# Second product of layer 2 by Strassen's scheme, with weight sums kept in DRAM

### What is the reference?

```python
# q, k, v: [4, 8, 576, 64], in chunks of 64
scores = scale * np.matmul(q_c, k_c.transpose(0, 1, 2, 4, 3))
attn = softmax(scores)
x = (attn @ v_c)                        # -> x: [2304, 512]
...
h = x @ moe_w_in                        # [512, 2048]
x = (h * np.tanh(softplus(h))) @ moe_w_out
...
h = x @ moe2_w_in                       # layer 2
g = np.where(h >= 1, h, np.where(h <= -1, 0.0, (h + 1) ** 2 / 4.0))
return g @ moe2_w_out
```

### What does the change do?

The second product also becomes seven products on sums and differences of blocks. A batch is 128 tokens of each of two tiles with four chunks of hidden features (two pairs); there are 36 batches of 42 matmuls. The four activation blocks of a batch are read from `g_scratch` by four transfers, VectorE makes four sums (`four_sums`), and the seven operands are split. Sums of both weights are made during tiles 1 to 4 of layer 1 (`make_sums`), stored in `sums`, and read back already summed. The results are put together by `copy_s1` and `empty_out`. During the last groups of the first product VectorE already makes the sums of the first two batches, and the clip of one half of the gate moves to ScalarE (a ReLU), with the minimum taken in `gate_of_p`. The last-but-one split of the first weights (`rest_of_a`) moves behind the last activations of layer 1. Buffers for gated results go from three to two each.

```diff
@@ SyncE
+            def load_for_sums(r):
...
+                sp.dma_start(at[:, HALF:3 * HALF], w2_in[2 * p]).then_inc(done, 16)
...
+            def store_sums(r):
+                sp.wait_ge(sums_made, 4 * (r + 1))
+                sp.dma_start(sums[r], pair_raw(r)).then_inc(sums_out[r % 2], 16)
             def load_pair(p):
...
+                sp.dma_start(pair_raw(p), sums[p]).then_inc(pair_in[p % 2], 16)
...
+            def load_g(b):
...
+                else:
+                    sp.wait_ge(g2_split, b - 3)
...
+                for k, (twin, e) in enumerate(((1, 0), (0, 0), (0, 1), (1, 1))):
+                    to = g_raw[g_slot(b)][:, HALF * k:HALF * k + HALF].rearrange("p (j n) -> p j n", j=2)
+                    g = g_scratch[2 * U + twin, 2 * q:2 * q + 2, :, e, P * i:P * i + P]
+                    sp.dma_start(to, g.rearrange("j p n -> p j n")).then_inc(g_in[g_slot(b)], 16)
@@ TensorE
-            def out_product(T, s):
...
+            def out_part(b, i, k, bank, start, free=None):
+
+                t, q = divmod(b, FPAIRS // 2)
+                for j in range(2):
+                    if t == 0:
+                        pe.wait_ge(wo_split, 2 * q + j + 1)
+                    gh, gl = g_op(b, i, j)
+                    wh, wl = (w[:, HALF * k:HALF * k + HALF] for w in a_slot(2 * q + j))
+                    first, last = start and q == 0 and j == 0, q == FPAIRS // 2 - 1 and j == 1
+                    pe.matmul(bank, gh, wh, start=first, stop=False, skip_group_check=True)
+                    pe.matmul(bank, gh, wl, start=False, stop=False, skip_group_check=True)
+                    mm = pe.matmul(bank, gl, wh, start=False, stop=last, skip_group_check=True)
+                return mm
+
+            def batch(b):
+
+                t, q = divmod(b, FPAIRS // 2)
+                y1, y26, y57, y34 = (ps[:, k, :].rearrange("p (h n) -> p h n", h=2) for k in Y_BANKS[t % 2])
+                pe.wait_ge(g2_split, b + 1)
+                if q == 0 and t == 0:
+                    pe.wait_ge(c12_made, GROUPS - 1)
+                if q == 0 and t == 1:
+                    pe.wait_ge(gate_p, GROUPS)
...
+                out_part(b, A11, B11, y1[:, 0, :], True).then_inc(part_done, 1)
...
+                out_part(b, A12, B21, y26[:, 0, :], True)
+                out_part(b, S2, T2, y26[:, 1, :], False).then_inc(part_done, 1)
...
+                out_part(b, S1, T1, y57[:, 0, :], True)
+                out_part(b, S3, T3, y57[:, 1, :], False).then_inc(part_done, 1)
+                if q == 0 and t == 0:
+                    pe.wait_ge(c12_made, GROUPS)
...
+                out_part(b, S4, B22, y34[:, 0, :], True)
+                out_part(b, A22, T4, y34[:, 1, :], False).then_inc(part_done, 1)
@@ ScalarE
             def square_of_p(n):
...
+                    act.activation(gp_sb[n % 2], ab_banks(n), ACT.Relu, bias=half[:, 0:1], scale=0.5).then_inc(relu_p, 1)
+                    act.wait_ge(relu_p, n - LATE + 1)
+                    act.activation(gp_sb[n % 2], gp_sb[n % 2], ACT.Square).then_inc(square_p, 1)
...
+            def round_g2(b):
+
+                act.wait_ge(gs_made, 4 * (b + 1))
...
+                else:
+                    act.wait_ge(part_done, 4 * (b - 2))
...
+                    act.copy(g_ops(b)[0], g_raw[g_slot(b)]).then_inc(g2_hi_made, 1)
@@ VectorE
+            def four_sums(at, made, done):
+
+                a21, a11, a12, a22, s1, s2, s4 = (at[:, HALF * i:HALF * i + HALF] for i in range(OPS))
+                dve.tensor_tensor(s1, a21, a22, ALU.add).then_inc(made, 1)
+                dve.tensor_tensor(a21, a11, a21, ALU.subtract).then_inc(made, 1)
+                dve.wait_ge(made, done + 1)
+                dve.tensor_tensor(s2, s1, a11, ALU.subtract).then_inc(made, 1)
+                dve.wait_ge(made, done + 3)
+                dve.tensor_tensor(s4, a12, s2, ALU.subtract).then_inc(made, 1)
...
+            def make_gs(b):
+
+                dve.wait_ge(g_in[g_slot(b)], 64 * g_fills(b))
+                four_sums(g_raw[g_slot(b)], gs_made, 4 * b)
+
+            def rest_of_g2(b):
...
+                    dve.tensor_tensor(lo, at, hi.bitcast(F32), ALU.subtract).then_inc(g2_split, 1)
+
+            def empty_out(t):
...
+                dve.tensor_tensor(e[:, 0:5:4, :], s1_sb[:, None, :].broadcast_to([P, 2, HALF]), y26,
+                                  ALU.add).then_inc(e_made, 1)
...
+                dve.tensor_tensor(e[:, 1:3, :], e[:, 5:7, :], y34, ALU.add).then_inc(e_made, 1)
 
             def group(n):
...
+                if GROUPS - 5 < n < GROUPS - 2:
+                    make_gs(n - (GROUPS - 4))
...
-                    if last and s + 1 in A_STEPS:
-                        make_s(A_STEPS.index(s + 1))
-                    if last and s in A_STEPS:
+                    if 0 < T < TILES - 1 and s in SUM_STEPS:
+                        make_sums(len(SUM_STEPS) * (T - 1) + SUM_STEPS.index(s))
+                    if last and s in A_STEPS and s < CHUNKS - 1:
                         rest_of_a(A_STEPS.index(s))
...
             rest_of_g(TILES - 1, CHUNKS - 1)
+            rest_of_a(FPAIRS - 2)
             rest_of_xx(0, "B21")
...
-            rest_of_g2(0)
             rest_of_g2(1)
-            clip_of_p(GROUPS - 1)
             make_c12(GROUPS - 1)
+            rest_of_w_out(FPAIRS - 2)
+            make_gs(2)
+            gate_of_s(GROUPS - 2)
+            rest_of_g2(2)
+            make_gs(3)
+            rest_of_w_out(FPAIRS - 1)
+            rest_of_g2(3)
             clip_of_s(GROUPS - 1)
+            make_gs(4)
             gate_of_p(GROUPS - 1)
+            rest_of_g2(4)
+            make_gs(5)
             gate_of_s(GROUPS - 1)
...
+            for b in range(5, BATCHES):
+                if b + 1 < BATCHES:
+                    make_gs(b + 1)
+                rest_of_g2(b)
+                if b % 4 == 1:
+                    empty_out(b // 4 - 1)
+            empty_out(TWINS * SUB - 1)
```

More of the change, by code:

```diff
@@ L63 @@
 OPS = 7
-A11, A12, A22, S1, S2, S3, S4 = range(OPS)
+S3, A11, A12, A22, S1, S2, S4 = range(OPS)
+T3, B11, B21, B22, T1, T2, T4 = range(OPS)
+SUM_STEPS = (2, 4, 8, 12)
 X_ORDER = ("T1", "B11", "B21", "T2", "T3", "T4", "B22")
@@ L70, with attention_then_two_ffns @@
 A_STEPS = (4, 6, 8, 9, 11, 13, 15)
-Y_BANKS = ((1, 6, 7), (4, 2, 3))
+Y_BANKS = ((1, 6, 7, 0), (2, 3, 4, 5))
+LATE = GROUPS - FPAIRS
+BATCHES = TWINS * SUB * FPAIRS // 2
+G_TAIL = 6
 Place = namedtuple("Place", "q k v prob pt ps row")
-def attention_then_two_ffns(nc, q_blocks, k_blocks, v_blocks, w1_in, w1_out, w2_in, w2_out, scratch, g_scratch, out):
+def attention_then_two_ffns(nc, q_blocks, k_blocks, v_blocks, w1_in, w1_out, w2_in, w2_out, scratch, g_scratch, sums, out):
     with ExitStack() as ctx:
@@ L94, in attention_then_two_ffns @@
         TW = 2 * TOK
-        raw = sb("raw", [P, 5 * TW + TOK])
+        raw = sb("raw", [P, 16 * TW + TOK])
         w_raw = raw[:, 0:RAW * 2 * D].rearrange("p (j n) -> p j n", j=RAW)
[L98 to L104, removed]
+        xg_hi = sb("xg_hi", [P, 2 * XT + TW], F32R)
+        xg_lo = sb("xg_lo", [P, 2 * XT + TW], F32R)
+        x_hi, x_lo = xg_hi[:, 0:2 * XT], xg_lo[:, 0:2 * XT]
+        g_hi, g_lo = (a[:, 2 * XT:2 * XT + TW].rearrange("p (b n) -> p b n", b=2) for a in (xg_hi, xg_lo))
+        gate_sb = raw[:, 3584:6656]
         h_sb = gate_sb[:, 0:TW].rearrange("p (b n) -> p b n", b=2)
-        y_sb = sb("y_sb", [P, XT])
-        att_in = sb("att_in", [P, 3 * D])
-        prob_pt = sb("prob_pt", [P, 2 * D])
+        att_in = raw[:, 6656:8192]
+        prob_pt = raw[:, 8192:9216]
         prob, pt = prob_pt[:, 0:D], prob_pt[:, D:2 * D]
-        spare = sb("spare", [P, TW])
-        ident, idle = spare[:, 0:P], spare[:, P:2 * P]
-        row = sb("row", [P, SUB, 4, 2, PAIRS])
+        ident, idle = raw[:, 9216:9344], raw[:, 9344:9472]
+        y_sb = raw[:, 11136:12672]
+        row = raw[:, 9984:9984 + SUB * 4 * HEADS].rearrange("p (u k e r) -> p u k e r", u=SUB, k=4, e=2)
         half = sb("half", [P, 1])
@@ L170, in attention_then_two_ffns @@
         }
[L171 to L175, removed]
-        u2_sb = [h_sb[:, 0, :], h_sb[:, 1, :]]
[L178 to L182, removed]
+        x_stage = raw[:, 4352:9728]
+        x_raw = {x: x_stage[:, TW * i:TW * i + TW] for i, x in
+                 enumerate(("B11", "B21", "B12", "B22", "T1", "T2", "T4"))}
+        x_raw["T3"] = x_raw["B12"]
+        u2_sb = [h_sb[:, 0, :], h_sb[:, 1, :]]
+        u3_sb = raw[:, 4 * TW:4 * TW + TOK]
+        gp_sb = [raw[:, TW * i:TW * i + TW].rearrange("p (b n) -> p b n", b=2) for i in range(2)]
+        sq_sb = raw[:, 2 * TW:3 * TW].rearrange("p (b n) -> p b n", b=2)
+        gs_sb = [a.rearrange("p (b n) -> p b n", b=2) for a in (raw[:, 3 * TW:4 * TW], y_sb[:, TW:2 * TW])]
         def ab_banks(n):
@@ L188, in d_bank, with g_slot, g_fills, g_ops @@
             return ps[:, D_BANKS[n % 3], 0:TOK]
[L191 to L194, removed]
```

(246 more changed lines are left out.)

144 lines of the change are left out of this document (81 added, 63 removed).

### What does the profiler show before the change?

How to read it: one execution, slowest core, us unless ns; L and a number is a source line. 1 busy time by engine, 2 the same in 40 slices (tenths; PEclk the granted TensorE clock), 3 DMA queues, 4 the chain that set the end, 5 groups by cost and what they waited for, 6 DMA issues and landing times.

```text
span 835.5 us, 13104 instructions
## 1 busy us (share of the span) xinstructions
PE 811.5 (97%) x5446; PEld 763.8 (91%) x5446; DVE 456.2 (55%) x794; ACT 296.9 (36%) x449; POOL 0.7 (0%) x6
## 2 busy tenths in 40 slices
PE   6899999999999999999998999999998999999998
PEld 5899999999999999999998998998996888888886
DVE  5787546526645554635766678677675222232232
ACT  4544322213312223212325455446554223222232
POOL 0000000000000000000000000000000000000000
PEclk8999999999999999999999999999999999999999
DMA  6642021012011103210220522424355343233342
GB/s 215 205 149 90 27 88 38 14 64 70 21 64 39 39 14 101 64 76 38 76 77 38 189 112 78 189 114 169 145 178 174 102 134 133 94 133 116 114 135 90
DMA packets 36187, 83.69 MB, mean 100 GB/s; under 512 B 3872, under 2 KB 5920, under 8 KB 36128
## 3 DMA queue, kind: packets, MB, share of 16 engines
q1 hardware_dynamic: 35696, 82.07, 28.8%
q10 hardware_dynamic: 432, 0.79, 0.2%
HBM read 54.53 MB, written 28.31 MB: 99 GB/s over the span
## 4 chain that ended last, share of the span: by engine, by line
PE 86%; DVE 7%; ACT 2%; issue 2%; DMA 2%; SPq 0%; ACTq 0%; DVEq 0%
PE ps L637 8%; PE ps L639 8%; PE ps L638 8%; PE ps L517 7%; PE ps L518 7%; PE ps L519 7%; PE ps L498 7%; PE ps L499 7%; PE ps L500 7%; PE ps L551 6%; PE ps L554 6%; PE ps L553 6%; PE ps L459 1%; PE ps L427 1%; DVE w_lo L977 1%
## 5 line engine op out<-in xcount | busy, mean ns | idle before, releaser
L727 ACT ACTIVATE gate_sb<-ps 128x384 f32<-128x384 f32 x96 | 47.2, 491 | 260.9 <-PE ps L500 250.3
L517 PE MATMUL ps<-g_hi,w_hi 128*128 128x384 f32 x384 | 130.4, 340 | 5.5 <-DVE g_lo L991 5.5
L518 PE MATMUL ps<-g_lo,w_hi 128*128 128x384 f32 x384 | 128.4, 334 | 0.0
L519 PE MATMUL ps<-g_hi,w_lo 128*128 128x384 f32 x384 | 128.3, 334 | 0.0
L498 PE MATMUL ps<-x_hi,w_hi 128*128 128x384 f32 x380 | 127.0, 334 | 0.0
L500 PE MATMUL ps<-x_hi,w_lo 128*128 128x384 f32 x380 | 127.0, 334 | 0.0
L499 PE MATMUL ps<-x_lo,w_hi 128*128 128x384 f32 x380 | 127.0, 334 | 0.0
L637 PE MATMUL ps<-w_hi,x_hi 128*128 128x512 f32 x288 | 112.8, 392 | 2.3 <-DVE x_lo L1073 2.3
L639 PE MATMUL ps<-w_hi,x_lo 128*128 128x512 f32 x288 | 112.8, 392 | 0.0
L638 PE MATMUL ps<-w_lo,x_hi 128*128 128x512 f32 x288 | 112.6, 391 | 0.0
L973 DVE CAST g_hi<-gate_sb 128x384 fp32r<-128x384 f32 x96 | 34.2, 356 | 92.1 <-PE ps L519 91.8
(11 more groups left out here) (122 smaller groups left out, 1204.5 us busy)
## 6 DMA issues: line engine op xcount, KB each, us to landing
g_scratch<-raw SPq DMA_DIRECT2D x32, 384.0 KB, 2.3
prob_pt<-g_scratch SPq DMA_DIRECT2D x24, 384.0 KB, 3.0
spare<-g_scratch SPq DMA_DIRECT2D x24, 384.0 KB, 3.0
raw<-w_in SPq DMA_DIRECT2D x24, 256.0 KB, 3.0
g_scratch<-y_sb SPq DMA_DIRECT2D x16, 384.0 KB, 2.4
scratch<-y_sb SPq DMA_DIRECT2D x6, 768.0 KB, 4.1
att_in<-q_blocks SPq DMA_DIRECT2D x16, 256.0 KB, 3.8
att_in<-v_blocks SPq DMA_DIRECT2D x16, 256.0 KB, 2.7
```

The lines of the kernel that those rows point to most:

```text
L517: pe.matmul(bank, wh, gh, start=(s == 0), stop=False)
L518: pe.matmul(bank, wh, gl, start=False, stop=False)
L519: mm = pe.matmul(bank, wl, gh, start=False, stop=(s == CHUNKS - 1))
```

### How long did it take before?

| | |
|---|---|
| time, median of 3 runs | 837.21 us (836.62 to 837.41) |
| profiled execution's own time | 837.27 us |
| its span | 835.5 us |
| TensorE matmuls busy | 811.5 us (97%), 5446 instructions |
| weight loads busy | 763.8 us (91%) |
| VectorE busy | 456.2 us (55%), 794 instructions |
| ScalarE busy | 296.9 us (36%), 449 instructions |
| DMA moved | 83.69 MB, mean 100 GB/s |

### What was expected?

The prediction took TensorE to bound the kernel and summed 837.2 - 13.6 (narrower matmuls) - 3.5 (last-stage start) - 2 (end of layer 1) + 3 (backlog) + 1 (weight sums) = 822 us, range 813 to 832 us.

### Did it help?

The kernel now needs 1.3% less time.

The changed kernel took 826.37 us (median of 4 runs, 825.99 to 826.67) against 837.31 us beside it: a ratio of 0.9868 with a 95% interval of 0.9851 to 0.9885, 10.9 us less. The profiled execution spans 824.4 us instead of 835.5.

The account below looks back on a forecast made before the run.

Parts of the forecast that it names:

- 0.120 us for a matmul of 256 columns: Last stage: estimated time per matmul, so 1,512 matmuls take 181.4 us instead of 195.0, saving 13.6 us.
- The slow side: Last stage: weight load not hidden, pitch stays 0.174 us, stage 263 us, kernel about 900 us; chance of slower 0.09.
- 3.5 us less at the start of the last stage: Before the last stage: first operands made early remove most of TensorE's 3.70 us idle behind VectorE's low parts.
- 3 us more for VectorE's backlog: Last stage: VectorE just keeps up but enters with a backlog of weights, activations and operands; 3 us added.
- the 512-byte packets: Last stage: small packets when activations are read back, taken as covered by loading four batches ahead; no time added.
- 1 us more for the weight sums in layer 1: Layer 1: 64 weight sums take 27 us of a half-idle VectorE; 1 us added.
- 2 us less at the end of layer 1: End of layer 1: a 2.02 us low part moves behind the last activations, cutting TensorE's 2.39 us loss by 2 us.

### Why was the prediction right?

The main cause of the outcome is the last stage: it took 187.0 us instead of 203.5, because 1,512 matmuls of 256 columns at 0.1198 us (181.1 us) replace 864 of 512 columns at 0.2257 us (195.0 us). That is 13.9 us of the 16.5; 3.1 us came from waits and a slow clock that are gone, and 0.5 us went to a longer end behind the last matmul. Against it stand 8.3 us lost in the last groups of the first product, which the prediction did not have. That its total still came out near is in part luck: 4 us that it charged and that did not come made up for half of them.

- **0.120 us for a matmul of 256 columns, read off the difference between 512 and 384 columns: right.** Measured: 0.1198 us, 13.9 us saved for 13.6 forecast. It held with little room, and that there was room was luck, as no row of the prediction showed the floor. With each matmul of the stage cut into two of 128 columns, each of these still took 0.1116 us, and with 64 columns 0.112 us at full clock; there a fixed cost of each pair of load and matmul sets the pitch, most likely the load of the 128 x 128 weights, which no run changed by itself. The Trainium skill, page TensorE: Matmul & The Clock Gate, section LDWEIGHTS (loading the stationary operand), gives the load time in ns as the columns divided by 1.2, an estimate of 107 ns for 128 columns; the 0.1116 us measured are close to it.
- **The slow side, that the weight load does not hide and the pitch stays at 0.174 us: did not happen.** At 0.1198 us the pitch lies 0.008 us above the floor of 0.1116 us, so if the load is that floor, it just fits under 256 columns.
- **3.5 us less at the start of the last stage: right, 3.1 us.** The prediction put 3.70 us of idle TensorE down to low parts of VectorE; 1.4 us of them were two waits for ScalarE's copies in the last group (0.57 and 0.83 us), and two such waits are still there (0.57 us each). For the low part of an operand TensorE stood idle 2.27 us before, and then had eight matmuls in 3.00 us at a granted clock of 0.50, the lower level of 1.2 GHz. Now the first matmul of the stage follows the last of the groups without a gap, at clock 1.00. What the last stage takes beyond its matmuls and its end fell from 5.0 us (203.5 - 195.0 - 3.5) to 1.9 us (187.0 - 181.1 - 4.0).
- **3 us more for VectorE's backlog: too much.** TensorE waits 0.55 and 0.44 us for VectorE in the whole stage. VectorE is busy 146 of 187 us there, and its sums never wait for a transfer (0.0 us idle in front of them), so the 512-byte packets cost nothing that shows.
- **1 us more for the weight sums in layer 1: none.** Up to 363.6 us the two traces differ by 0.13 us, though VectorE is busy 22.9 us longer in them (232.1 instead of 209.2 us).
- **2 us less at the end of layer 1, put down to the low part that moves: the size was near, the cause half wrong.** TensorE's wait of 2.39 us is gone and the stretch is 2.7 us shorter. With that low part of VectorE alone put back in front of the activations, TensorE waited only 0.92 us. The other 1.47 us are the four weight sums that stood there too and are now made in tiles 1 to 4; that the size was near is luck by half.
- **The step that failed is one that is missing: the last groups of the first product got no price.** The prediction spoke of the wider weight split only as a backlog. But while these groups run, the split stands in program order between a copy that waits for TensorE and a sum that TensorE waits for. High part and low part grew from 1.04 and 1.23 us to 1.69 and 2.02 us, as 1,792 columns are split instead of 1,024. The loop had no room for it: before, a group took 7.28 us without a split and 7.47 us with the narrower one, so the loop already set the pace by a little, and it became 8.92 us long in six groups. With the split cut to 1,024 columns (which leaves a part of the weights out) the last groups took 56.05 us instead of 64.67 and the kernel 817.5 us; with the full split moved behind the copies and the sum, the early ones of these groups had a period of 7.47 us again and the kernel took 822.2 us, the rest lost to three other waits of 1.4 to 1.7 us. With the ReLU taken off ScalarE instead the last groups stayed at 64.74 us and the kernel at 827.9 us. ScalarE and VectorE were each busy only about 42 of those 64.67 us: it is where the split stands in the order, not the load of the engines.

The sum came out 4.4 us low (822 against 826.4): 8.3 us that it did not have, less some 4 us for backlog and weight sums that did not come; the other terms were off by 0.3 to 0.7 us.

### What carries over to other kernels?

Before making matmuls narrower in order to have fewer columns, measure the pitch of the weight load by itself: here the pitch with 128 x 128 weights never fell below 0.112 us, so of the widths measured (64, 128, 256, 384 and 512 columns) 256 is the narrowest that still gains. When side work for a later stage is widened inside a running loop, don't compare it with the engines' idle share; follow the chain round one period (here copy, square, split, sum, product), and count the side work in full if it stands between a wait for the bounding engine and what that engine waits for, and the loop has no room left. A wait that one removed item seems to explain may be made of several; put one back alone.

### What did the hardware show that was not expected?

- The pitch of loads and matmuls of 128 x 128 weights was 0.1116 us with 128 columns and 0.112 us with 64 columns at full clock, 0.1198 us with 256. The Trainium skill, page TensorE: Matmul & The Clock Gate, section Back-to-back issue gap, gives 81 ns for 128 columns and 131 ns for 512; the traces here show 111.6 and 225.7 ns, so they don't agree with it for this kernel's fp32r operands.
- With 64 columns, TensorE's granted clock went from 1.00 to 0.50, the lower of its two levels, early in the last stage (matmuls on record all the time, no gap) and stayed there: 4,689 matmuls in 1,000 us, 0.2133 us each, and 1,930.7 us for the kernel. With 128 columns it stayed at 1.00.
